# First head's parts, hash matrix, value weights and last pair's sums moved in a fused attention, expert and channel-mix kernel

**Trace summary.** How to read it: one execution, slowest core, us unless ns; L and a number is a source line. 1 busy time by engine, 2 the same in 40 slices (tenths; PEclk the granted TensorE clock), 3 DMA queues, 4 the chain that set the end, 5 groups by cost and what they waited for, 6 DMA issues and landing times.

```text
span 558.9 us, 9681 instructions
## 1 busy us (share of the span) xinstructions
PE 537.4 (96%) x3288; PEld 430.0 (77%) x3288; DVE 379.2 (68%) x786; ACT 337.9 (60%) x729; POOL 17.5 (3%) x32
## 2 busy tenths in 40 slices
PE   5889999999999999989999999989999999999997
PEld 4767766777777777669877888758978978988986
DVE  3687867777777777652655347577889994992581
ACT  2687768787777777834676555666755750830420
POOL 2000000000000000000040101010100000000000
PEclk9799999999999999999999999999999999999999
DMA  5745545555555545035222331204221001001001
GB/s 145 191 123 130 154 128 139 139 141 137 146 135 148 134 122 169 2 106 109 61 57 57 92 77 23 57 2 139 87 76 38 20 1 44 13 2 56 1 1 56
DMA packets 27090, 48.37 MB, mean 87 GB/s; under 512 B 4432, under 2 KB 12208, under 8 KB 26928
## 3 DMA queue, kind: packets, MB, share of 16 engines
q1 hardware_dynamic: 26656, 47.13, 32.1%
q10 hardware_dynamic: 400, 0.79, 0.6%
HBM read 21.12 MB, written 4.77 MB: 46 GB/s over the span
## 4 chain that ended last, share of the span: by engine, by line
PE 71%; DVE 12%; ACT 7%; DMA 4%; issue 4%; SPq 1%; DVEq 0%; ACTq 0%; POOL 0%; POOLq 0%
PE mixed L556 10%; PE turned L536 9%; PE score L523 8%; PE score L1523 6%; PE score L524 5%; PE score L1043 5%; PE mixed L1523 5%; PE side L1523 4%; PE turned L1523 3%; PE mixed L1043 3%; PE mixed L1150 2%; PE turned L1125 2%; PE side L1043 2%; PE score L1110 2%; DVE sq L1653 2%
## 5 line engine op out<-in xcount | busy, mean ns | idle before, releaser
L704 DVE TENSOR_REDUCE smin<-score 128x1 f32<-128x768 f32 x96 | 91.7, 955 | 33.5 <-PE score L524 30.2
L618 ACT ACTIVATE prob<-score,sbias,ssc 128x768 f32<-128x768 f32 x96 | 95.4, 994 | 17.2 <-DVE sbias L707 14.7
L632 ACT COPY probT<-turned 128x384 f32<-128x384 f32 x144 | 63.7, 477 | 35.6 <-PE turned L536 35.4
L523 PE MATMUL score<-arena 128*128 128x384 f32 x192 | 75.7, 394 | 6.4 <-ACT prob L618 3.6
L536 PE MATMUL turned<-ident,prob 128*128 128x128 f32 x576 | 79.2, 274 | 0.9 <-ACT probT L632 0.9
L536 PEld LDWEIGHTS turned<-ident,prob 128*128 128x128 f32 x576 | 68.9, 141 | 5.7 <-issue 1.7
L556 PE MATMUL mixed<-probT,v_nat 128*64 128x384 f32 x360 | 67.8, 498 | 0.0
L523 PEld LDWEIGHTS score<-arena 128*128 128x128 f32 x192 | 36.8, 192 | 37.9 <-issue 30.4
L524 PE MATMUL score<-arena 128*128 128x384 f32 x192 | 66.0, 344 | 0.0
L1349 DVE TENSOR_REDUCE e_smin<-score 128x1 f32<-128x128 f32 (+5 forms) x48 | 29.4, 618 | 18.3 <-PE score L1113 18.3
L1667 DVE RECIPROCAL res<-res 128x512 f32<-128x512 f32 x12 | 40.2, 3353 | 0.4
(11 more groups left out here) (164 smaller groups left out, 1037.1 us busy)
## 6 DMA issues: line engine op xcount, KB each, us to landing
arena<-arena SPq DMA_DIRECT2D x45, 192.0 KB, 3.3
arena<-early SPq DMA_DIRECT2D x32, 192.0 KB, 3.4
early<-early SPq DMA_DIRECT2D x32, 192.0 KB, 3.0
qk<-in_qT_dram SPq DMA_DIRECT2D x16, 192.0 KB, 3.7
v_nat<-in_v_dram SPq DMA_DIRECT2D x8, 384.0 KB, 3.2
rinv_b<-rinv_rows_d SPq DMA_DIRECT2D x16, 192.0 KB, 3.4
out_dram<-res SPq DMA_DIRECT2D x12, 256.0 KB, 2.0
qk<-in_kT_dram SPq DMA_DIRECT2D x15, 192.0 KB, 3.8
```

The source lines that it names most:

```text
L523: pe.matmul(o, qhl[h][:, w], khh[h][:, cols(n)], start=True, stop=False)
L618: act.activation(prob[s % 2][:, :, :], score[s % 2][:, :, 0:HALF], ACT.Exp, bias=sbias[:, s % 2, :], scale=ssc[:, s % 2, :], accum_out=ssu ...
L632: act.copy(*turned_copy(p, s, half)).then_inc(probT_act, 1)
L704: dve.tensor_reduce(smin[:, b, :], score[b][:, :, 0:HALF], AX.XY, ALU.min).then_inc(min_ready, 1)
```

**Timings so far.**

- time, median of 3 runs: 557.95 us (557.71 to 559.05)
- profiled execution: 560.67 us, span 558.9 us
- busy: PE, DVE, ACT, POOL: 537.4, 379.2, 337.9, 17.5 us
- chain that ended last: PE, DVE, ACT, DMA, issue: 71%, 12%, 7%, 4%, 4%
- PE busy in 0 to 30, 30 to 85, 85 to 232 us: 22.00, 52.69, 146.59 us
- granted clock in these stretches: 0.89, 1.00, 1.00
- hash matrix issued by SP; first query load issued: 0.89 us; 1.53 us
- first score matmul, and what it waited for: 14.30 us, the bit rows by DMA
- rows of sums to DRAM, last pair, in the chain of waits: 1.72 us
- GpSimd's spread of sums in the expert stage, one: 0.83 us

**Reference program.**

```python
q_bits = (np.einsum('bhsd,dk->bhsk', q, proj) > 0)   # 6 bits; k_bits alike
mask = q_bucket[:, :, :, None] == k_bucket[:, :, None, :]
scores = scale * np.matmul(q, k.transpose(0, 1, 3, 2))
scores = np.where(mask, scores, -1000000000.0)
attn = np.exp(scores - max); attn /= sum + 1e-09
x = np.matmul(attn, v)            # 16 heads of 64, 768 x 768 scores each
```

**Modification.** Four things are moved. The first head's high part goes into a tile of its own (`first_hl`), from which copies are made, and the hash bits of the first head are kept ahead of its low part. The hash matrix is loaded by GpSimd's queue instead of SP's and ACT's. The raw value weights lie in the space of `qk`, and are loaded in step 7 instead of behind the last transposes. The last pair's sums are spread by GpSimd (`rinv_w`) and turned by three transposes for each half, without DRAM. With that `put_rows` leaves `move` and stands behind it in the step of every other pair.

```diff
-            qk = [sb(f"qk{n}", [P, S], F32) for n in range(2)]
+            qk_all = sb("qk", [P, 2, S], F32)
+            qk = [qk_all[:, n, :] for n in range(2)]
...
-            wvg_raw = prob_all[:, :, :, :].rearrange("p b a n -> p (b a n)")[:, 0:VGW]
+            wvg_raw = qk_all[:, :, :].rearrange("p a n -> p (a n)")[:, 0:VGW]
...
-                return () if p < 1 else (2,)
+                return () if p < 1 else (2, 3) if p == PAIRS else (2,)
...
+            def by_rows(p):
+                return mixes_in(p) and p < PAIRS
...
                     sp.dma_start(klm_[low], lo_[low]).then_inc(operands_moved[n], 16)
-                    if h == 0 and mixes_in(p):
-                        put_rows(p, i)
-                    sp.wait_ge(k_moved[n], n_kk[n](p, "kk1", i))
+                    if p >= 0:
+                        sp.wait_ge(k_moved[n], n_kk[n](p, "kk1", i))
                     sp.dma_start(qhl_[low], lo_[up]).then_inc(bits_moved[n], 16)
...
-                sp.wait_ge(hash_zeroed, 1)
-                sp.dma_start(hash_f[0:D, 0:NB], proj).then_inc(hash_loaded, 16)
                 sp.dma_start(qk[0][0:D, :], q_d[0]).then_inc(qk_loaded[0], 16)
...
                         if prepares_in(p, h):
                             move(p, h, i)
-                        if h == 0 and mixes_in(p):
-                            if p == PAIRS:
-                                put_rows(p, i)
+                        if h == 0 and by_rows(p):
+                            put_rows(p, i)
                             widen(p, i)
...
                         sp.dma_start(mlp_all[:, :], w_qk.rearrange("p c e n -> p (c e n)")).then_inc(w_loaded[0], 16)
+                        sp.dma_start(wvg_raw, w_vg.rearrange("p c n -> p (c n)")).then_inc(w_loaded[1], 16)
...
                 run_steps(sp, step)
-                sp.wait_ge(turn_done, n_turn(PAIRS, (1, 1)))
-                sp.dma_start(wvg_raw, w_vg.rearrange("p c n -> p (c n)")).then_inc(w_loaded[1], 16)
...
                 pool.memset(hash_f[:, :], 0.0).then_inc(hash_zeroed, 1)
+                pool.wait_ge(hash_zeroed, 1)
+                pool.dma_start(hash_f[0:D, 0:NB], proj).then_inc(hash_loaded, 16)
+                pool.dma_start(hash_f[D:P, 3 * NB:4 * NB], proj).then_inc(hash_loaded, 16)
...
+                pool.wait_ge(rinv_ready, n_den(PAIRS, 1))
+                for h in range(2):
+                    pool.tensor_tensor(rinv_w[:, :, h, :], ones[:, :].unsqueeze(1).broadcast_to([P, NT, D]),
+                                       rinv[h].unsqueeze(2).broadcast_to([P, NT, D]), ALU.mult).then_inc(last_wide, 1)
...
                 def turn_rinv(p, n, i):
+                    if p == PAIRS:
+                        pe.wait_ge(last_wide, 2)
+                        wait_side(pe, p, ("R", n), i)
+                        for j in range(HT):
+                            ins = pe.transpose(side[:, j * P:(j + 1) * P],
+                                               rinv_w[:, n * HT + j, :, :].rearrange("p h d -> p (h d)"), ident[:, :])
+                        ins.then_inc(side_filled, 1)
+                        return
...
+                        if (p, h) == (0, 0):
+                            pe.wait_ge(first_q_hi, 1)
...
-                pe.wait_ge(rows_ready, n_R(PAIRS, 0))
+                pe.wait_ge(last_rinv_b, 2)
...
+                    if p == PAIRS:
+                        act.copy(rinv_b[:, cols(n)], side[:, 0:HALF]).then_inc(last_rinv_b, 1)
+                        return
...
-                act.wait_ge(hash_zeroed, 1)
-                act.dma_start(hash_f[D:P, 3 * NB:4 * NB], proj).then_inc(hash_loaded, 16)
...
-                split_hi_part(-1, 1, 0)
+                act.wait_ge(qk_loaded[0], 32)
+                act.activation(first_hl, qk[0][:, :], ACT.Copy, scale=scale_qk[:, :]).then_inc(hi_done, 1)
...
-                split_lo_part(-1, 1, 0)
                 dve.wait_ge(bit_const, 2 + 3 * NQ)
                 keep_bits(-1, 1, 0)
+                dve.wait_ge(hi_done, n_split(-1, 1, 0))
+                dve.scalar_tensor_tensor(out=lo[0][:, :], in0=qk[0][:, :], scalar=scale_qk[:, :],
+                                         in1=first_hl.bitcast(F32), op0=ALU.mult, op1=ALU.subtract).then_inc(lo_done, 1)
+                dve.tensor_copy(qhl[0][0:D, :], first_hl[0:D, :]).then_inc(first_q_hi, 1)
```

More of the change, by code:

```diff
@@ L205, in attention @@
             prob = [prob_all[:, n, :, :] for n in range(2)]
-            wvg_raw = prob_all[:, :, :, :].rearrange("p b a n -> p (b a n)")[:, 0:VGW]
+            wvg_raw = qk_all[:, :, :].rearrange("p a n -> p (a n)")[:, 0:VGW]
             probT = [[sb(f"probT{n}{h}", [P, NT, S], F32) for h in range(2)] for n in range(2)]
+            rinv_w = v_nat[0][:, :, :, :].rearrange("p a t d -> p (a t d)").rearrange("p (t h d) -> p t h d", t=NT, h=2)
             rinv_rows = sb("rinv_rows", [2 * NT, P], F32)
@@ L246, in attention @@
             bits_out = sem("bits_out")
+            first_q_hi = sem("first_q_hi")
+            first_hl = early[:, 2 * S:3 * S]
             den_ready = sem("den_ready")
@@ L250, in attention @@
             rows_out = sem("rows_out")
+            last_wide = sem("last_wide")
+            last_rinv_b = sem("last_rinv_b")
             rinv_b_loaded = sem("rinv_b_loaded")
@@ L320, in attention @@
             n_slot = per_step(lambda p: list(range(SLOTS)) if scores_in(p) else [])
-            n_R = per_step(lambda p: [0] if mixes_in(p) else [])
+            n_R = per_step(lambda p: [0] if by_rows(p) else [])
             n_half = per_step(lambda p: [0, 1] if mixes_in(p) else [])
-            n_rows = per_step(lambda p: ["out"] if mixes_in(p) else [], by=16)
-            n_wide = per_step(lambda p: [0, 1] if mixes_in(p) else [], by=16)
+            n_rows = per_step(lambda p: ["out"] if by_rows(p) else [], by=16)
+            n_wide = per_step(lambda p: [0, 1] if by_rows(p) else [], by=16)
             rinv_d = nc.dram_tensor("rinv_rows_d", [2 * NT, P], F32, kind="Internal").ap()
@@ L347, in wait_side @@
                     pe.wait_ge(bits_done, n_bit(p2, c2[1], i))
+                elif by_rows(p2):
+                    pe.wait_ge(rows_ready, n_R(p2, 0, i))
                 else:
-                    pe.wait_ge(rows_ready, n_R(p2, 0, i))
+                    pe.wait_ge(last_rinv_b, c2[1] + 1)
             def wait_turned(eng, p, s, half, i):
@@ L653, in act_part @@
                 act.activation(sbias[:, 0, :], scale_qk[:, :], ACT.Exp)
-                split_hi_part(-1, 1, 0)
+                act.wait_ge(qk_loaded[0], 32)
+                act.activation(first_hl, qk[0][:, :], ACT.Copy, scale=scale_qk[:, :]).then_inc(hi_done, 1)
                 act.wait_ge(hi_done, n_split(-1, 1, 0))
-                first = [t[0][:, :].bitcast(F32) for t in (qhl, khh, qm)]
-                act.dma_start(first[1][0:D], first[0][D:P]).then_inc(k_moved[0], 16)
-                act.dma_start(first[1][D:P], first[0][D:P]).then_inc(k_moved[0], 16)
+                first = first_hl.bitcast(F32)
+                act.dma_start(khh[0][0:D, :].bitcast(F32), first[D:P]).then_inc(k_moved[0], 16)
+                act.dma_start(khh[0][D:P, :].bitcast(F32), first[D:P]).then_inc(k_moved[0], 16)
                 act.wait_ge(qm_zeroed, 1)
-                act.dma_start(first[2][D:P], first[0][0:D]).then_inc(operands_moved[0], 16)
+                act.dma_start(qm[0][D:P, :].bitcast(F32), first[0:D]).then_inc(operands_moved[0], 16)
                 run_steps(act, step)
@@ L693, in store @@
                     dve.wait_ge(mixed_done, n_half(p, half, i))
-                    dve.wait_ge(rinv_b_loaded, n_wide(p, 1, i))
+                    if p == PAIRS:
+                        dve.wait_ge(last_rinv_b, half + 1)
+                    else:
+                        dve.wait_ge(rinv_b_loaded, n_wide(p, 1, i))
                     dst = xT[:, bass.ds(i * 2 + (p - 1), 1), 1 + half * HALF:1 + (half + 1) * HALF].rearrange("d c s -> d (c s)")
```

**Outcome.** The edit cost 1.3% of the run time.

| | before | after |
|---|---|---|
| time, median of 4 runs | 558.29 us | 565.74 us (564.34 to 566.32) |
| ratio, 95% interval | | 1.0128 (1.0108 to 1.0147) |
| profiled execution, span | 560.67, 558.9 us | 566.32, 564.5 us |
| PE busy, 85 to 232 us | 146.59 us | 143.67 us |
| VectorE's wait for the sums, 7 stores | 10.8 us | 21.3 us |

The profiled execution of before is 2.4 us above its median; the part on the hardware says where most of that lies. So the spans differ by 5.6 us and the medians by 7.45.

The account below looks back on a forecast made before the run. The prediction took TensorE to set the pace in the attention stage, with pairs of 27.6 us. It summed 557.95 + 8 - 1.8 - 0.3 to near 563.8 us, range 559.0 to 568.0.

Parts of the forecast that it names:

- The late sums delay the store, and the store delays everything behind it on VectorE: Half way through each of seven attention pairs: VectorE's store waits for the reciprocal sums and comes some 1.6 us later.
- 8 us for seven pairs: Attention pairs: later stores cost 1.0 to 1.5 us in each of seven pairs, estimated as 8 us added.
- 1.8 us saved at the start: Kernel start: bits no longer wait behind the 1.02 us low split, first loads issued about 0.6 us sooner; some 1.8 us saved.
- 0.3 us saved at the end: Kernel end: TensorE loses its 1.68 us value-weight wait, but waits for GpSimd's spreads and does six transposes; 0.3 us saved.
- The other side, that slack absorbs the later stores and the kernel takes 555.5 us: Rival: slack between engines absorbs later stores, no pair grows, start and end give 555.5 us; chance of faster 0.08.

**Why the forecast of a slower kernel was right, and where its terms were off.**

The main cause of the 7.45 us is one line that moved: the issue of the reciprocal sums' first transfer (`put_rows`) now stands behind all operand moves of the step. With that line alone put back into the changed kernel it took 558.35 us, 1.07 below the 559.42 of the kernel before on the same chip, where the whole change was 7.45 above before. With that move alone made in the kernel before, it took 566.34, 6.92 above. So the move costs 6.9 us by one way and 8.5 by the other.

- **The late sums delay the store, and the store delays everything behind it on VectorE.** Right. In a pair of the changed kernel the sums were kept at 158.95 us and sent at 160.69; in a pair of before at 156.20 and 156.46. So they are sent 1.48 us later. VectorE's waits for the sums grew from 10.8 to 21.3 us, 1.5 us for each of seven pairs, where a store some 1.6 us later was forecast. When the stores were made not to need the sums, with every transfer issued as late as in the change, all six measured steps took 27.6 us and the kernel 557.03 us. So the way is store, minimum, exponential, score, and not the query loads that are also issued later. There is a smaller direct way: in two pairs PE's value products waited for the store itself, 1.2 us in all.
- **8 us for seven pairs.** Right in size. The forecast took 1.0 to 1.5 us a pair from one pair of the kernel before that had happened to wait 3.17 us and had lost 1.5. Measured: the six steps grew by 6.52 us between the profiles (5.02 with the move alone), so 0.8 to 1.1 us each, and the seventh pair lies in the stretch behind. That is less than the 1.5 us by which the waits grew, because a wait of up to 1.70 us costs nothing: steps take 27.60 us up to there, and 25.90 us plus the wait beyond, in all thirty steps of five kernels within 0.04 us. By this rule the seven waits of the changed kernel, 2.56 to 4.08 us, lose 9.3 us. The kernel before already lost 1.5 us in its one uneven pair, which the forecast did not take off; the difference of 7.8 us, an estimate from these steps and waits, is close to the forecast's 8. PE could not make it up: from 85 to 232 us it was busy for 146.59 us before, and for 143.67 us in the changed kernel.
- **1.8 us saved at the start: wrong in size.** The failed step is the sum of two gains, bits that no longer wait 1.02 us behind the low split and first loads issued some 0.6 us sooner (1.6 us together; no row shows the rest), with all else at the start held as it was. The first query load was issued sooner, at 0.75 instead of 1.53 us. But on GpSimd's queue the matrix was issued at 1.29 and 1.98 us and ready for VectorE at 5.96 us, where SP's and ACT's queues had it ready at 3.23; and GpSimd made PE's identity behind these issues, so PE's opening transposes began at 3.34 instead of 1.63 us and ended at 7.01. The chain of waits goes through these transposes and not through the matrix. So the hash matmul began at 6.94 instead of 5.78 us, the bits at 7.95 instead of 7.57. That the first score still came at 14.02 us instead of 14.30 is due to the transfers: the bits' trip to DRAM took 2.02 us instead of 3.62, their last transfer 2.68 instead of 1.99. With the sums early and the matrix back on SP's and ACT's queues, the bits began at 6.43 us, but the last transfer took 3.70 us and the first score came at 14.51. So the transfers cannot be held as they were; why they took longer or shorter stays open. At full clock in both, the first copy of the sums comes at 42.39 us in the changed kernel and at 42.66 in the kernel with only the sums moved, whose start is that of before: 0.27 us saved. With the changed kernel's start and stores that leave out the sums it came at 42.07, which makes 0.59. The Trainium skill, "DMA: Bandwidth & Descriptors", section "SWDGE vs HWDGE vs iDMA", says that the SP and ACT path sets up faster than GpSimd's; the trace agrees with the direction, with 2.34 us from issue to use (0.89 to 3.23) against 3.98 (1.98 to 5.96).
- **0.3 us saved at the end: right.** With the sums early again, the stretch from the seventh copy of the rows to the first value product took 34.09 us against 34.41. The wait of 1.68 us for the value weights is gone, and PE's transposes of the spread sums took its place: two groups of 0.55 us, the first after a wait of 0.48 us for GpSimd. Timeline of after:

```profile
239.73 1.62 POOL L502 TENSOR_TENSOR v_nat<-ones,rinv_both 128x384 f32<-128x384 f32 x2 [233.65 <-DVE rinv_both L715]
...
241.41 0.55 PE L521 MATMUL side<-ident,v_nat 128*128 128x128 f32 x3 [0.48 <-POOL v_nat L502]
...
243.32 0.55 PE L521 MATMUL side<-ident,v_nat 128*128 128x128 f32 x3
...
251.33 0.40 PE L1075 MATMUL score<-wvg_h,arena 128*128 128x260 f32 x2
```

- **The other side, that slack absorbs the later stores and the kernel takes 555.5 us**, did not happen for the sums (its terms add up to 555.85). There was slack, 1.70 us of waiting in each pair, but six of the seven stores of the kernel before already used 0.96 to 1.67 us of it. The other parts of the change together, with the sums early, are worth -1.07 us, with an interval from -2.0 to +0.2; they could not have paid for the 6.9 to 8.5 us of the move.

**What to carry to other kernels.**

In a queue that issues in order, moving one small transfer behind a group of others delays it by the waits of that group, here 1.5 us, behind a trip of the bits through DRAM that took 3.10 us; ask who waits for the small one, and what stands behind that reader in its engine's order. An uneven step of the old profile is a free experiment: the one pair that had waited longer gave the price of the delay before anything ran. Set each step against its wait: here the first 1.70 us were free and the rest was lost in full, which says both what a delay costs and how much of it is harmless. When a load goes to another queue, count from the issue to the first use on the new queue, and count what that engine had to do next: here PE's identity came 1.7 us later.

**What the runs showed of the hardware.**

The kernel before does not always start at the same clock. In its profile PE waited 2.60 us for the bits and from 14 to 22 us the granted clock was 0.57 of 2.4 GHz in the mean: 1.00 up to 14.7 us, 0.50, which is its lower level of 1.2 GHz, in 15.5 to 16.0 and 20.0 to 21.5 us, and 1.00 again from 22. With only the sums moved, the same start with a wait of 2.58 us kept 1.00.

```profile
14.00:22.00 8.00, 6.56 (x24) 5.95 (x25) 4.09 (x11) 3.66 (x7) 0.00 (x0) 0.57 0.90 232
```

```profile
14.00:22.00 8.00, 5.78 (x34) 4.92 (x35) 5.00 (x13) 4.73 (x10) 0.00 (x0) 1.00 0.83 227
```

The first copy of the sums came at 44.30 and 42.66 us in these two, with the first score at 14.30 us in both: the lower clock costs 1.64 us, which is most of the 1.91 us that the profiles of before and after differ by at the start. With the hash matrix on SP's and ACT's queues in the changed kernel, PE idled for 3.84 us, the clock was 0.50 over the same stretch, its lower level of 1.2 GHz, and the first copy came at 45.06 us; the 2.4 us by which that kernel's median lies above the one with GpSimd's queue agree with it. The Trainium skill, "TensorE: Matmul & The Clock Gate", section "HAM oscillation — how this bites in real kernels", says that waits for DMA between matmuls throw the clock back; the trace agrees for the waits of 2.60 and 3.84 us, and shows with 2.58 us a nearly equal one that did not. Why the bits' last transfer landed so late there, 3.70 us in the chain of waits against 2.68 in the changed kernel, no run here shows.
